# Block 1's probabilities transposed by VectorE squares and sixteen DMA moves instead of TensorE

### Which function is being tuned?

```python
kv_pool = kv.reshape(B, H // 4, 4, W // 4, 4, C).mean(axis=(2, 4))   # 768 keys of 128
k = v = kv_pool.reshape(B, -1, C) @ w_sr
s = (q @ k.transpose(0, 2, 1)) / np.sqrt(C)                          # 12288 x 768
a = np.exp(s - s.max(-1, keepdims=True))
a /= a.sum(-1, keepdims=True) + 1e-09
x = a @ v                                                            # 12288 x 128
h = x @ w1_in; x = np.maximum(0.01 * h, h) @ w1_out                  # 128 -> 2048 -> 128
h = x @ w2_in
g = np.where(h >= 1, h, np.where(h <= -1, 0, (h + 1) ** 2 / 4))
out = g @ w2_out
```

### Which lines change?

Block 1 is treated as the steady blocks are: VectorE transposes its four tiles in squares (slots 4 to 7 of iteration 0), sixteen DMAs move the squares, eight issued by SP and eight by ScalarE (two in each of the slots 8 to 11), and ScalarE and VectorE split the moved chunks into halves in slots 13 to 15. TensorE's 24 transposes of block 1 are gone and the values of block 1 go from slots 7 to 12 to slots 14 and 15. Block 2's scores, exponentials and normalisations go one slot later, and the low half of its queries is made by VectorE in slot 6 instead of by GpSimd. The order of block 1's queries in memory follows the new transpose.

```diff
-BY_PE = 2
+BY_PE = 1
+STEADY_FROM = 2
-FIRST_TRANSPOSE = {6 + i: (2 * i, 2 * i + 1) for i in range(KC // 2)}
-FIRST_VALUE = {7 + i: (2 * i, 2 * i + 1) for i in range(KC // 2)}
-NEXT_SCORE = {7 + 2 * t: t for t in range(SUB)}
-NEXT_EXP = {8 + 2 * t: t for t in range(SUB)}
-NEXT_NORMALISE = {9 + 2 * t: t for t in range(SUB - 1)}
-NEXT_BLOCK = {10 + 2 * t: t for t in range(SUB - 2)}
+FIRST_SQUARES = {4: 0, 5: 1, 6: 2, 7: 3}
+FIRST_MOVES = {8 + i: i for i in range(QUADS)}
+FIRST_SPLIT = {13 + i: (2 * i, 2 * i + 1) for i in range(KC // 2)}
+FIRST_VALUE = {14: (0, 1), 15: (2, 3, 4, 5)}
+NEXT_SCORE = {8 + 2 * t: t for t in range(SUB)}
+NEXT_EXP = {9 + 2 * t: t for t in range(SUB)}
+NEXT_NORMALISE = {10 + 2 * t: t for t in range(SUB - 1)}
+NEXT_SQUARES = {13: 0, 15: 1}
+NEXT_LOW_SLOT = 6
...
+            def move_first_squares():            # SP
+                sp.wait_ge(squares1_ready, SUB)
+                sp.wait_ge(w1i_split, QUARTERS)
+                sp.wait_ge(w2i_split, 1)
+                for i in range(QUADS):
+                    for j in range(QUADS // 2):
+                        sp.dma_start(moved[j * SQ:(j + 1) * SQ, i * KEYS:(i + 1) * KEYS],
+                                     squares[i * SQ:(i + 1) * SQ, j * KEYS:(j + 1) * KEYS]).then_inc(pT1_moved, 16)
...
             for n in range(1, QUARTERS):         # GpSimd
                 split_w1_in(n)
-            split_queries(2)
             split_weight(W2I_RAW, w2i_hi, w2i_lo, w2i_loaded, w2i_hi_done, w2i_split)
...
+            def move_squares(i):                 # ScalarE
+                act.wait_ge(squares1_ready, SUB)
+                act.wait_ge(w1i_split, QUARTERS)
+                act.wait_ge(w2i_split, 1)
+                for j in range(QUADS // 2, QUADS):
+                    act.dma_start(moved[j * SQ:(j + 1) * SQ, i * KEYS:(i + 1) * KEYS],
+                                  squares[i * SQ:(i + 1) * SQ, j * KEYS:(j + 1) * KEYS]).then_inc(pT1_moved, 16)
...
                     if do.first and s == FC - 1:
-                        act.wait_ge(scores_ready, SUB * (BY_PE + 1))
+                        for k in FIRST_SPLIT[s]:
+                            transposed_hi(1, k)
+                        exponentials(2, NEXT_EXP[s])
+                        attended_hi(1)
+                        act.wait_ge(scores_ready, SUB * 3)
                         split_queries(3)
...
                         if s in FIRST_EXP:
                             exponentials(1, FIRST_EXP[s])
-                        for k in FIRST_TRANSPOSE.get(s, ()):
-                            transposed_hi(1, k)
                         if s == LAST_NORMALISE_SLOT:
                             normalise(1, SUB - 1)
                         if s == NEXT_Q_SLOT:
                             split_queries(2)
-                        if s in NEXT_EXP:
+                        if s in FIRST_MOVES:
+                            move_squares(FIRST_MOVES[s])
+                        if s in NEXT_EXP and s < FC - 1:
                             exponentials(2, NEXT_EXP[s])
                         if s in NEXT_NORMALISE:
                             normalise(2, NEXT_NORMALISE[s])
+                        if s in FIRST_SPLIT and s < FC - 1:
+                            for k in FIRST_SPLIT[s]:
+                                transposed_hi(1, k)
...
                             normalise(1, FIRST_EXP[s - 1])     # VectorE
-                        for k in FIRST_TRANSPOSE.get(s, ()):
-                            transposed_lo(1, k)
+                        if s in FIRST_SQUARES:
+                            transpose_squares(1, FIRST_SQUARES[s])
+                        if s == NEXT_LOW_SLOT:
+                            split_queries(2)
                         if s in NEXT_SCORE:
                             row_max(2, NEXT_SCORE[s])
-                        if s in NEXT_BLOCK:
-                            transpose_squares(2, NEXT_BLOCK[s])
+                        for k in FIRST_SPLIT.get(s, ()):
+                            transposed_lo(1, k)
+                        if s in NEXT_SQUARES:
+                            transpose_squares(2, NEXT_SQUARES[s])
...
                         for k in FIRST_VALUE.get(s, ()):       # TensorE
                             values(1, k, None)
-                        for k in FIRST_TRANSPOSE.get(s, ()):
-                            transpose(1, k)
                         if s in NEXT_SCORE:
                             score(2, NEXT_SCORE[s])
```

More of the change, by code:

```diff
@@ L280, in build @@
         squares_ready, pT_moved = sem("squares_ready"), sem("pT_moved")
+        squares1_ready, pT1_moved = sem("squares1_ready"), sem("pT1_moved")
         h1_ready, g1_hi_done, g1_split, g1_used = (
@@ L319, in move_squares @@
             def move_squares(a):
-                sp.wait_ge(squares_ready, SUB * (a - BY_PE + 1))
+                sp.wait_ge(squares_ready, SUB * (a - STEADY_FROM + 1))
                 sp.wait_ge(pT_split, KC * a)
-                if isinstance(a, int) and a == BY_PE:
-                    sp.wait_ge(w1i_split, QUARTERS)
-                    sp.wait_ge(w2i_split, 1)
                 for i in range(QUADS):
@@ L335, in iteration @@
                     load_queries(j + 3)
+                if do.first:
+                    move_first_squares()
                 if do.mlp2_end:
@@ L440, in exponentials @@
                 act.wait_ge(max_ready, SUB * a + t + 1)
-                if not (isinstance(a, int) and a <= BY_PE):
-                    act.wait_ge(squares_ready, SUB * (a - BY_PE - 1) + t + 1)
+                if isinstance(a, int) and a == STEADY_FROM:
+                    act.wait_ge(squares1_ready, t + 1)
+                elif not (isinstance(a, int) and a < STEADY_FROM):
+                    act.wait_ge(squares_ready, SUB * (a - STEADY_FROM - 1) + t + 1)
                 nc.scalar.activation(probs[t][:], scores_of(a, t), ACT.Exp, bias=neg_max[:, t:t + 1],
@@ L453, in transposed_hi @@
                     act.wait_ge(probsT_ready, KC * a + k + 1)
+                elif isinstance(a, int) and a == 1:
+                    act.wait_ge(pT1_moved, 16 * MOVES)
                 else:
-                    act.wait_ge(pT_moved, 16 * MOVES * (a - BY_PE + 1))
+                    act.wait_ge(pT_moved, 16 * MOVES * (a - STEADY_FROM + 1))
                 source, out = (probsT_of(a, k), pT_hi[k][:]) if by_pe(a) else (pT_raw[k], by_quad(pT_hi[k]))
                 nc.scalar.activation(out, source, ACT.Copy).then_inc(pT_hi_done, 1)
+            def move_squares(i):
[5 more added lines that the diff above has]
+                                  squares[i * SQ:(i + 1) * SQ, j * KEYS:(j + 1) * KEYS]).then_inc(pT1_moved, 16)
             def attended_hi(a):
@@ L520, in iteration @@
                         nc.scalar.activation(g1_hi[s % RING][:], h1[s % HBANKS], ACT.Relu).then_inc(g1_hi_done, 1)
-                    if do.values and s == FC - 1:
+                    if do.values and s == FC - 1 and not do.first:
                         attended_hi(j + 1)
                     if do.first and s == FC - 1:
-                        act.wait_ge(scores_ready, SUB * (BY_PE + 1))
+                        for k in FIRST_SPLIT[s]:
[3 more added lines that the diff above has]
+                        act.wait_ge(scores_ready, SUB * 3)
                         split_queries(3)
@@ L593, in transposed_lo, with split_queries @@
                 dve.wait_ge(pT_hi_done, KC * a + k + 1)
-                nc.vector.tensor_tensor(pT_lo[k][:], probsT_of(a, k), pT_hi[k][:].bitcast(F32),
-                                        ALU.subtract).then_inc(pT_split, 1)
+                source, hi, lo = ((probsT_of(a, k), pT_hi[k][:], pT_lo[k][:]) if by_pe(a) else
+                                  (pT_raw[k], by_quad(pT_hi[k]), by_quad(pT_lo[k])))
+                nc.vector.tensor_tensor(lo, source, hi.bitcast(F32), ALU.subtract).then_inc(pT_split, 1)
+            def split_queries(a):
+                dve.wait_ge(q_hi_done, a + 1)
+                nc.vector.tensor_tensor(q_lo[:], q_raw[:], q_hi[:].bitcast(F32), ALU.subtract).then_inc(q_split, 1)
             def transpose_squares(a, t):
                 dve.wait_ge(probs_ready, probs_made(a, t + 1))
-                if isinstance(a, int) and a == BY_PE:
+                made = squares_ready
+                if isinstance(a, int) and a == 1:
                     dve.wait_ge(lin_ready, 1)
                     dve.wait_ge(w1i_split, QUARTERS)
+                    made = squares1_ready
+                elif isinstance(a, int) and a == STEADY_FROM:
+                    dve.wait_ge(pT1_moved, 16 * MOVES)
                 elif t == 0:
-                    dve.wait_ge(pT_moved, 16 * MOVES * (a - BY_PE))
+                    dve.wait_ge(pT_moved, 16 * MOVES * (a - STEADY_FROM))
                 nc.vector.transpose(squares_by_tile[:, t],
                                     probs[t][:].rearrange("p (k q r) -> p k q r", q=QUADS,
```

(6 more changed lines are left out.)

### What did one profiled run look like?

How to read it: one execution, slowest core, us unless ns; L and a number is a source line. 1 busy time by engine, 2 the same in 40 slices (tenths; PEclk the granted TensorE clock), 3 DMA queues, 4 the chain that set the end, 5 groups by cost and what they waited for, 6 DMA issues and landing times.

```text
span 1325.1 us, 20433 instructions
## 1 busy us (share of the span) xinstructions
PE 1306.6 (99%) x5804; PEld 1065.4 (80%) x5804; DVE 1053.8 (80%) x1610; ACT 945.3 (71%) x1698; POOL 797.3 (60%) x568
## 2 busy tenths in 40 slices
PE   5999999999999999999999999999999999999998
PEld 5878888888888888888888888888888888888886
DVE  6688878878878788787887877878878778787777
ACT  4677867767668677686776766867768678676666
POOL 4636657466475573765746747557476574674646
PEclk9999999999999999999999999999999999999999
DMA  9022020120210202202112021020220211202000
GB/s 374 9 56 49 17 64 21 43 55 8 63 43 21 63 5 58 55 8 63 27 37 58 6 63 48 16 63 11 52 55 8 63 32 31 56 4 53 4 5 17
DMA packets 26568, 59.11 MB, mean 45 GB/s; under 512 B 6704, under 2 KB 6832, under 8 KB 25904
## 3 DMA queue, kind: packets, MB, share of 16 engines
q1 hardware_dynamic: 26256, 58.48, 15.9%
q10 hardware_dynamic: 288, 0.33, 0.1%
HBM read 17.89 MB, written 6.29 MB: 18 GB/s over the span
## 4 chain that ended last, share of the span: by engine, by line
PE 96%; DVE 1%; DMA 1%; ACT 0%; issue 0%; SPq 0%; POOLq 0%; POOL 0%; DVEq 0%
PE sums L762 14%; PE sums L758 14%; PE sums L759 14%; PE hidden L762 13%; PE hidden L758 13%; PE hidden L759 13%; PE attn L758 5%; PE attn L762 5%; PE attn L759 5%; DMA stages<-kvT 1%; SPq L296 0%; ACT probs L443 0%; DVE probs L628 0%; PE sums L787 0%; DVE stages L681 0%
## 5 line engine op out<-in xcount | busy, mean ns | idle before, releaser
L425 POOL TENSOR_TENSOR g_lo<-stages,g_hi 128x512 fp32r<-128x512 f32 x382 | 525.7, 1376 | 486.7 <-ACT g_hi L506 484.9
L701 DVE SCALAR_TENSOR_TENSOR g_lo<-hidden,g_hi 128x512 fp32r<-128x512 f32 x384 | 262.0, 682 | 175.5 <-ACT g_hi L520 173.5
L520 ACT ACTIVATE g_hi<-hidden 128x512 fp32r<-128x512 f32 x384 | 230.0, 599 | 229.5 <-PE hidden L762 222.7
L664 DVE SCALAR_TENSOR_TENSOR stages<-stages 128x512 f32<-128x512 f32 x368 | 294.1, 799 | 22.0 <-ACT stages L537 20.5
L681 DVE TENSOR_TENSOR stages<-hidden,stages 128x512 f32<-128x512 f32 x384 | 265.4, 691 | 12.7
L537 ACT ACTIVATE stages<-hidden 128x512 f32<-128x512 f32 x368 | 221.2, 601 | 68.5 <-PE hidden L762 40.7
L506 ACT ACTIVATE g_hi<-stages 128x512 fp32r<-128x512 f32 x384 | 242.1, 630 | 22.9 <-DVE stages L681 22.7
L420 POOL TENSOR_TENSOR pT_lo<-stages,pT_hi 128x512 fp32r<-128x512 f32 x132 | 217.7, 1649 | 0.0
L758 PE MATMUL sums<-g_hi,w2o_lo 128*128 128x512 f32 x384 | 151.5, 395 | 1.1 <-ACT stages L514 1.1
L762 PE MATMUL sums<-g_lo,w2o_hi 128*128 128x512 f32 x384 | 151.8, 395 | 0.6 <-POOL g_lo L425 0.4
L758 PE MATMUL hidden<-x_hi,w2i_lo 128*128 128x512 f32 x384 | 151.7, 395 | 0.0
(11 more groups left out here) (123 smaller groups left out, 2059.1 us busy)
## 6 DMA issues: line engine op xcount, KB each, us to landing
stages<-stages SPq DMA_DIRECT2D x352, 96.0 KB, 2.1
outT<-stages SPq DMA_DIRECT2D x24, 256.0 KB, 2.0
q_raw<-qT SPq DMA_DIRECT2D x23, 256.0 KB, 2.7
stages<-kvT SPq DMA_DIRECT2D x11, 512.0 KB, 8.8
stages<-w_out SPq DMA_DIRECT2D x2, 1024.0 KB, 15.0
stages<-w_in SPq DMA_DIRECT2D x2, 1024.0 KB, 14.3
stages<-w_inT SPq DMA_DIRECT2D x1, 1024.0 KB, 13.5
stages<-kvT SPq DMA_DIRECT2D x2, 256.0 KB, 12.8
```

The costliest lines, as they stand in the source:

```text
L425: nc.gpsimd.tensor_tensor(g2_lo[s % RING][:], g2[s % RING], g2_hi[s % RING][:].bitcast(F32), ALU.subtract).then_inc(g2_split, 1)
L520: nc.scalar.activation(g1_hi[s % RING][:], h1[s % HBANKS], ACT.Relu).then_inc(g1_hi_done, 1)
L664: nc.vector.scalar_tensor_tensor(g2[s % RING], g2[s % RING], 1.0, g2[s % RING], ALU.min, ALU.mult).then_inc(bent_done, 1)
L701: nc.vector.scalar_tensor_tensor(g1_lo[s % RING][:], h1[s % HBANKS], 0.0, g1_hi[s % RING][:].bitcast(F32), ALU.max, ALU.subtract).then_inc ...
```

### What were the times without the change?

| | |
|---|---|
| time, median of 3 (lowest to highest) | 1326.91 us (1326.72 to 1326.94) |
| the profiled execution: its own time, its span | 1326.98 us, 1325.1 us |
| TensorE (PE) busy, matmuls | 1306.6 us (99%), 5804 |
| VectorE (DVE) busy | 1053.8 us (80%) |
| ScalarE (ACT) busy | 945.3 us (71%) |
| GpSimd (POOL) busy | 797.3 us (60%) |
| chain that ended last | PE 96%, DVE 1%, DMA 1% |

### What happened to the run time?

About level: a run takes 0.33% more time than it did.

The kernel got slower: 1331.35 us against 1326.89 us, a ratio of 1.0033 (95% interval 1.0024 to 1.0042), 4.46 us more. The profiled execution's span is 1329.2 us, against 1325.1 before.

A forecast was written before the change was run, and what follows sets the result against it. TensorE was taken to bound the kernel, in iteration 0 too. The terms -2.65 + 0.8 + 1.0 + 0.5 gave about -0.4 us, so 1326.5 us, range 1324.5 to 1329.0.

The forecast's parts named there:

- The gain: TensorE, iteration 0: three groups of block 1's transposes go away, at most 2.65 us, 0.20% of the time.
- VectorE's added work: Slots 4 to 7: four square transposes plus the queries' low half make VectorE fall behind; 0.8 us of waits, slots 7 and 8.
- ScalarE's moves: Slots 8 to 11: two issues per slot, some 1.2 us a pair, delay block 2's exponentials; 1.0 us in the sum.
- the strongest way to the other side: If issuing on ScalarE doesn't overlap its activations, late exponentials hold TensorE and splits end later: 1328.5 us, slower than before.
- The last values: Slot 15: the last values pile up behind the last splits of the moved chunks, some 0.5 us.
- The later iterations: After iteration 0: they keep their work and should only shift.

### Why was the prediction wrong?

It forecast 1326.5 us, about no change, and the kernel took 1331.35 us. The main cause is that two VectorE instructions were held by GpSimd: with the GpSimd work put at another moment, and none left out, the kernel took 1328.45 us, 2.90 us less, and iteration 0's stretch 40.61 us in place of 43.49, 2.88 us less.

- **The gain.** The prediction took 2.65 us off TensorE for the 24 transposes. That was right: without its waits, iteration 0's stretch is 35.99 us in the changed kernel (43.49 - 7.50) and also in the kernel before once the 2.65 us and its own 0.31 us of waits are taken off (38.95 - 2.96).
- **VectorE's added work, 0.8 us.** This step failed. It added durations of VectorE's rows, 0.97 us for a square transpose, as if they were fixed. The lost time there was 4.11 us. With GpSimd's split moved behind, so that neither instruction was held, it was 1.24 us; so 0.4 us of the miss was size, and 2.87 us was a cost that the sum didn't have. It is about what the two held instructions grew by, 1.36 and 1.53 us. Of the 1.24 us, 0.45 came as forecast, from a square ahead of the low half that frees a bank. The other 0.79 came by way of ScalarE, which the prediction didn't see: the square also stands ahead of the inverse sum that ScalarE's normalisation waits for (1.01 us instead of 0.15 before the change), so ScalarE's next high half was late and VectorE stood idle 0.53 us for it.
- **What the prediction overlooked.** It read the queries' low half as work that VectorE gets, and not as work that GpSimd loses. Without it GpSimd's split of the second layer's weights starts at 46.40 us and not at 50.74 us: 1.30 us of that are the low half itself, most of the rest is the 2.74 us that GpSimd had waited for its input. Its first cast then meets VectorE's normalisation of the third tile (1.97 us in place of 0.61), and its second cast meets the low half of the queries itself (2.18 us; 0.65 when GpSimd was out of the way). In the kernel before, the casts ran beside VectorE instructions with an operand in PSUM, and those took their 0.68 us there as elsewhere. Giving the low half to VectorE in the kernel before, and nothing else, made the normalisation 1.95 us and the kernel 1328.02 us, 1.14 us slower (an interval of 0.9999 to 1.0018 for the ratio, so the rows say this more surely than the total).
- **Why they are held.** That they wait for GpSimd's instruction is shown; the reason inside the chip no run shows. The Trainium skill says on the page "SBUF — State Buffer", section "Who interferes with whom", that VectorE and GpSimd share a pair of SBUF ports, for which a VectorE instruction with two SBUF inputs contends with a GpSimd instruction that reads SBUF. The same section of the Trainium skill says that a VectorE instruction in a two-port mode contends too, and that whichever of the two engines issues first has the pair for its whole instruction while the other blocks fully. The traces agree: 1.97 and 2.18 us beside a cast of 1.89 us, each ending about 0.5 us after it, and the square transposes, with one input, stay at 0.97 us. The queries' low half has two SBUF inputs. The normalisation has one tile as input, so by that rule it would have to be in a two-port mode, which no row here names.
- **ScalarE's moves.** The prediction reckoned with 1.0 us of late exponentials (its own bounds, 0.2 to 1.1 us twice, have their middle at 1.3); 1.72 and 0.60 us were lost there, 2.32 in all, and with ScalarE's eight moves left out the kernel took 1329.06 us, 2.29 us less. The mechanism was right and the term was undersized: a pair of issues took 1.33 and 1.41 us rather than 1.2, and of the second only the length of one activation (0.5 us) was hidden. What the term lacked besides is that ScalarE, which takes its work in order, first waits for the squares: it was free from 54.24 us and issued its first pair at 57.04, so that the activation behind it came 0.9 us late. Leaving out the moves took away this wait and the issues together, so their shares aren't shown. What the prediction gave as the strongest way to the other side, 1328.5 us, is about what remains without the hold, but its condition held only in part: issues did overlap an activation under way.
- **The last values.** 0.5 us was forecast for slot 15, and 1.07 us was lost in slots 14 and 15 against 0.31 before: right in kind, 0.3 us short. The later iterations kept their length, as forecast.
- **The sum.** -2.65 (transposes) + 2.87 (hold) + 1.24 (VectorE's added work) + 2.32 (ScalarE's moves) + 0.76 (last values) = 4.54 us, which is iteration 0's loss. With the weight split and ScalarE's moves both left out iteration 0 came out 0.44 us shorter than before the change: the transposes' gain is nearly eaten up by VectorE's squares and the last values even then.

What stays open: whether a different place for the moves, or earlier squares, would keep the exponentials in time wasn't tried.

### What carries over to other kernels?

When an instruction leaves GpSimd's queue, everything behind it starts earlier; before reckoning with the relief, look at which VectorE instructions without an operand in PSUM will now run at that moment, and add the rest of the GpSimd instruction to those that can be held: here a normalisation in place and the subtractions of two SBUF tiles, but not the square transposes. A held instruction shows as a long busy row and not as idle time, so compare the longest duration of a line with its median. An engine that issues DMAs in order with its own work pays for each issue: here eight on ScalarE, with the wait in front of them, cost almost the whole gain of 24 transposes.

### What did the runs show of the hardware?

- The hold goes both ways: with the low half given to VectorE in the kernel before, a cast that started 0.3 us after it took 2.37 us in place of 1.89.
- Issuing overlaps an activation that is already running: one pair of issues ran from 58.57 to 59.98 us beside an activation from 58.47 to 59.07, and the next activation started at 60.09.
- With SP and ScalarE issuing at once, the moves landed after a median of 3.1 (SP) and 3.0 us (ScalarE), against 2.1 us for SP's same eight moves with ScalarE's left out, and for the moves by SP alone in the later blocks.
- With one zeroed tile standing for four weight halves TensorE ran 0.5% slower at the same granted clock of 1.00 (1252.39 against 1245.77 us). The first layer's matmuls, which don't read that tile, were slower as well, at a mean pitch of 0.2336 us in place of 0.2323 from 200 to 680 us; the cause is open.
